# Moving the turns of q and k of later batches into the tail of the period before

## The chip, the cores and the metric

The kernel runs on one core of one Trainium2 chip. Its metric is the device time of one execution in microseconds; the time before is the median of three runs.

## The reference

Three layers follow each other on float32 data, for 4 batches of 576 positions and 512 columns.

1. Attention over 8 heads of 64 columns. Heads 0 to 3 look at the last 32 positions, heads 4 to 7 at every fourth of the last 128.
2. A mixture of four causal attention heads ("experts"), each with its own projections `wq`, `wk`, `wv`, `wo`; each position takes the two experts with the largest gate.
3. A mixture of eight feed-forward experts (512 to 1024 to 512, relu), with one expert per position, which may be carried on from the position before.

```python
attn = softmax(where(mask, q @ k.T / 8, -1e9)) @ v          # per head
x = attn.transpose(0, 2, 1, 3).reshape(B, S, 512)
for e in range(4):                                          # second layer
    a = softmax(causal((x @ wq[e]) @ (x @ wk[e]).T / 8))
    out += gate[e] * (a @ (x @ wv[e]) @ wo[e])
out[b, s] = p[e] * (relu(x[b, s] @ w1[e]) @ w2[e])          # third layer, e by position
```

The change touches layer 1 alone: how q and k come to stand with their 64 columns on the partitions, as TensorE needs them for the scores.

## The kernel before, in words

**Stages.** The first layer of batch 0 runs by itself (`pe_first`, `dve_first`). Then three steady periods run, a = 1, 2, 3: each does the first layer of batch a and, between its steps, the second layer of batch m = a - 1 (`pe_steady`, `act_steady`, `dve_steady`). A last period does the second layer of batch 3; routing and the third layer follow. In the profiled execution period a = 2 goes from about 121.4 to 201.2 us and a = 3 to 280.2 us, counted from the first projection of batch a - 1 to that of batch a.

**Order.** Every engine's order is written out by hand, one call after another. An engine that waits for a semaphore holds up all that stands behind it in its own list. SP issues the loads of q, k and v and the stores of the second layer's rows (`load_qk`, `load_v`, `store_y`) in one such list (the loop over `a` at L447).

**The heads.** They are taken in four pairs (`PAIRS`): 0 and 2 with the plain window (three groups of scores each), 1 and 3 with the dilated one (four groups each). `pe_scores` (L739) makes the scores of a group; `dve_mask` adds the band and takes the maximum; ScalarE makes the exponents; `dve_norm` scales them; `pe_probs` turns them, ScalarE moves them, `pe_values` multiplies with v, and `move_x` moves the result. Steps of the second layer have names that end in 2: `pe_scores2`, `dve_mask2`, `dve_sums2`, `dve_norm2`, `pe_probs2`, `pe_values2`, `move_out2`.

**q and k.** For batches 1 to 3 `load_qk` (L353) brings each pair in blocks of 32 x 32 elements, in pieces of 32 elements: eight DMAs a pair, four for q and four for k, into one of two places `raw[s]`, s = pair mod 2. `turn_qk` (L1416) turns the 32 x 32 blocks on VectorE (STREAM_TRANSPOSE), once for q and once for k, into `qT[s]` and `kT[s]`; L1428 is that of a plain pair and L1425 that of a dilated one. A turn waits for its load, and for the scores of the pair that last used the same `qT[s]`, which is a pair of the same batch for pairs 2 and 3. The load of pair i waits until pair i - 2 is turned, since both use one `raw[s]`.

**Where the turns stand.** `dve_steady` (L2030) has batch a's eight turns in period a: pair 0's at its head, pair 1's two between the first masks, pair 2's two further on, pair 3's two in the middle (L2081 and L2091), the first right ahead of `dve_sums2(3)` and `dve_norm2(3, 0)`, the second right ahead of `move_x(4)`. The end of the list is `dve_norm2(9, 0)`, `move_out2(9)`, `move_proj(a, 0)`, `dve_logits`, `move_proj(a, 2)`.

**Around it.** `pe_probs2(m, 3, 0)` needs `dve_norm2(3, 0)`; `pe_values(a, 5)` writes the bank that `move_x(4)` empties; `pe_scores2(m, 0)` at the head of a period needs the four moved projections of q and k, the last of which on VectorE is `move_proj(a, 2)`.

Of the kernel before, what the change touches and what calls it, by code (L numbers as in the profile page):

```python
# [16 lines left out]
P = 128  # L17


B, H, S, DH = 4, 8, 576, 64  # L20
# [3 lines left out]
EF, F = 8, 1024  # L24
# [8 lines left out]
QD = 48  # L33
KP, KD = QP + WINDOW, QD + WINDOW
SEQ = S // DILATION
QROW = 64
QCOLS = 2 * S
NB = 3
PAIRS = [(False, 0), (True, 2), (False, 1), (True, 3)]
QROWS = 72  # L40
JT = S // QROWS
# [19 lines left out]
XBUF = 4  # L61
# [14 lines left out]
def build(nc, q, k, v, w_gate, wq, wk, wv, wo, w_gate2, w_local, w1, w2, out, xs):  # L76
    with ExitStack() as ctx:
# [37 lines left out]
        wor = sb("wor", [P, PAIR_E, EF + 1])  # L115

        raw_all = sb("raw_all", [P, 4 * JT * 2 * DH])
        raw = [[raw_all[:, (2 * s + n) * JT * 2 * DH:(2 * s + n) * JT * 2 * DH + S] for n in range(2)] for s in range(2)]
        raw_h = [[raw_all[0:QROWS, (2 * s + n) * JT * 2 * DH:(2 * s + n + 1) * JT * 2 * DH].rearrange(
            "x (h j d) -> x h j d", h=2, j=JT) for n in range(2)] for s in range(2)]  # L120
        v_plain = sb("v_plain", [KP, S // QP, 2, DH])
        v_dil = sb("v_dil", [KD, SEQ // QD, DILATION, 2, DH])


        qT = [sb(f"qT{s}", [P, QCOLS]) for s in range(2)]
        kT = [sb(f"kT{s}", [P, S]) for s in range(2)]
        sm = [sb(f"sm{i}", [P, S]) for i in range(2)]
        pr = [sb(f"pr{i}", [P, S]) for i in range(2)]
        pt = [sb(f"pt{i}", [P, 512]) for i in range(2)]
# [83 lines left out]

        w1_fix = carve(raw_all, 0, NC, F)
        w2_fix = carve(stage_b, 0, NF, D)
        x_all = carve(qT[0], 0, XBUF, 2 * P)
        x_slot = qT[1][:, 0:2 * P]
        xT = [qT[1][:, (1 + i) * 2 * P:(2 + i) * 2 * P] for i in range(2)]
        hid = kT[0][:, 0:2 * F // PIECES_X]
        hidT = kT[1][:, 0:2 * F // PIECES_X]  # L220
        hidT_last = pr[0][:, 0:2 * F // PIECES_X]
        w2_last = raw_all[:, 0:NF * D].rearrange("x (c d) -> x c d", c=NF)
        y_all, y_last = carve(sm[0], 0, 2, DW), sm[1][:, 0:DW]
# [202 lines left out]
        @block.sync  # L426
        def _(sp):
            load_qk(sp, 0, 0)
            load_qk(sp, 0, 1)
            load_v(sp, 0, 0)  # L430
            load_qk(sp, 0, 2)
            load_v(sp, 0, 1)
            load_qk(sp, 0, 3)
            sp.dma_start(wo_sb, wo.rearrange("(x e) d n -> (e d) x n", e=2)).then_inc(router_loaded, 16)
            sp.dma_start(wr_sb[:, :, 0:EF], w_gate2.rearrange("(c p) n -> p c n", p=P)).then_inc(router_loaded, 16)
            sp.dma_start(wr_sb[:, :, EF:EF + 1], w_local.rearrange("(c p) n -> p c n", p=P),
                         allow_slow_non_contiguous=True).then_inc(router_loaded, 16)
            load_v(sp, 0, 2)
            load_v(sp, 0, 3)
            sp.dma_start(wv_sb[:, :, EA * DH:], w_gate.rearrange("(c p) n -> p c n", p=P)).then_inc(w_loaded, 16)  # L440
            for e in range(EA):
                for t, src in ((wq_sb, wq), (wk_sb, wk), (wv_sb, wv)):
                    sp.dma_start(t[:, :, e * DH:(e + 1) * DH],
                                 src[e].rearrange("(c p) n -> p c n", p=P)).then_inc(w_loaded, 16)


            for a in range(B + 1):  # L447
                m = a - 1
                if 0 < a < B:
                    load_qk(sp, a, 2)  # L450
                if 0 < a < B:
                    load_qk(sp, a, 3)
                if 0 < a < B:
                    load_v(sp, a, 2)
                if a + 1 < B:
                    load_qk(sp, a + 1, 0)
                if 0 < a < B:
                    load_v(sp, a, 3)
                if a + 1 < B:
                    load_qk(sp, a + 1, 1)  # L460
                if m >= 0:
                    store_y(sp, m, 0)
                    store_y(sp, m, 1)
                if a + 1 < B:
                    load_v(sp, a + 1, 0)
                if m >= 0:
                    store_y(sp, m, 2)
                if m >= 0:
                    store_y(sp, m, 3)
                if a + 1 < B:  # L470
                    load_v(sp, a + 1, 1)
                if m >= 0:
                    store_y(sp, m, 4)


            sp.wait_ge(table_ready, 1)

            def load_next(s, first=False):
                if not first:
                    sp.wait_ge(ffw_loaded, 32 * s)  # L480
                buf = sp.value_load(tab_i[0:1, 0, bass.ds(s, 1)], min_val=0, max_val=NBUF - 1)
                nxt = sp.value_load(tab_i[0:1, 1, bass.ds(s, 1)], min_val=0, max_val=EF - 1)
                go = sp.value_load(tab_i[0:1, 2, bass.ds(s, 1)], min_val=0, max_val=1)
                sp.wait_ge(ff_done, s + 1)
                sp.dma_start(w1_sb[:, bass.ds(buf, 1), :].rearrange("p o (c f) -> p (o c) f", c=NC),
                             w1[bass.ds(nxt, 1)].rearrange("o (c p) f -> p (o c) f", p=P),
                             cond=go).then_inc(ffw_loaded, 16)
                sp.dma_start(w2_sb[:, bass.ds(buf, 1)].rearrange("p o a (c d) -> p (o a c) d", d=D),
                             w2[bass.ds(nxt, 1)].rearrange("o (n p) d -> p (o n) d", p=P),
                             cond=go).then_inc(ffw_loaded, 16)  # L490

            used = slots_used(sp)
            load_next(0, True)
            with sp.Fori(1, used - NBUF) as s:
                load_next(s)
# [243 lines left out]
        def pe_scores(pe, b, G):  # L739
            if b is None:  # L740
                turn_over(pe, SA, 2 if G >= 6 else 0)
                return
            i, dil, g, blks = group(G)
            s = i % 2
            M, nk = ROWS, KEYS[dil]
            if g == 0 and b == 0:
                d, c = moved_uses(4 * i + 3)
                pe.wait_ge(use_moved_d, d)
                pe.wait_ge(use_moved_a, c)
                pe.wait_ge(q_zeroed, 2)  # L750
            elif g == 0:
                pe.wait_ge(qk_turned, turned_pairs(b, i))
            if b == 0:
                if G == 0:
                    pe.wait_ge(band_p_ready, 1)
                if G >= 2:
                    pe.wait_ge(masked, G - 1)
            else:
                pe.wait_ge(masked, b * GA + G)
            for m, (blk, k0) in enumerate(blks):  # L760
                q0 = blk * QUERIES[dil]
                for h in range(2):
                    rows = slice(h * DH, (h + 1) * DH)
                    last = pe.matmul(scores_bank(b, G)[h * QROW:(h + 1) * QROW, m * nk:(m + 1) * nk],  # L764
                                     qT[s][rows, q0:q0 + QROW], kT[s][rows, k0:k0 + nk], start=True, stop=True)
            last.then_inc(s_done, 1)

        def pe_probs(pe, b, G):
# [622 lines left out]
        def use_views(n):  # L1391
            bank_n = use_bank(n)[:, 0:4 * QROWS]
            i, j = divmod(n, 4)
            dil, c = PAIRS[i]
            to = (qT, kT)[j // 2][i % 2][:, 0:S]
            if dil:
                return (to.rearrange("x (r p j) -> x r p j", r=DILATION, j=2)[:, :, :, j % 2],
                        bank_n.rearrange("x (r p) -> x r p", r=DILATION))
            return (to.rearrange("x (p j) -> x j p", j=JT)[:, 4 * (j % 2):4 * (j % 2) + 4, :],
                    bank_n.rearrange("x (j p) -> x j p", j=4))  # L1400
# [15 lines left out]
        def turn_qk(dve, b, i, n):  # L1416

            s = i % 2
            if n == 0:
                dve.wait_ge(qk_loaded[s], 64 + 128 * ((b - 1) * 2 + i // 2 + 1))  # L1420

                dve.wait_ge(s_done, b * GA + ENDS[i - 2] if i >= 2 else (b - 1) * GA + ENDS[i + 2])
            to = (qT, kT)[n][s][:, 0:S]
            if PAIRS[i][0]:
                nc.vector.transpose(to.rearrange("x (r u) -> x u r", r=DILATION),  # L1425
                                    raw[s][n].rearrange("x (u r) -> x u r", r=DILATION)).then_inc(qk_turned, 1)
# [602 lines left out]

        def dve_steady(dve, m, a):  # L2030

            turn_qk(dve, a, 0, 0)
            turn_qk(dve, a, 0, 1)
            move_proj(dve_copy, dve, m, 4)
            dve_mask2(dve, m, 0, 0)
            turn_qk(dve, a, 1, 0)
            dve_mask2(dve, m, 0, 1)
            dve_mask(dve, a, 0)
            move_proj(dve_copy, dve, m, 6)
            dve_mask(dve, a, 1)  # L2040
            turn_qk(dve, a, 1, 1)
            dve_norm(dve, a, 0)
            dve_mask(dve, a, 2)
            dve_mask2(dve, m, 1, 0)
            turn_qk(dve, a, 2, 0)
            dve_mask2(dve, m, 1, 1)
            dve_norm(dve, a, 1)
            move_proj(dve_copy, dve, m, 8)
# [2 lines left out]
            dve_gates(dve, m, 1)  # L2051
            dve_gates(dve, m, 2)
            dve_gates(dve, m, 3)
            turn_qk(dve, a, 2, 1)
            dve_mask(dve, a, 4)
            dve_norm(dve, a, 2)
            move_x(dve_copy, dve, m, a, 0)
# [20 lines left out]
            move_proj(dve_copy, dve, m, 12)  # L2078
            dve_mask2(dve, m, 3, 1)
            dve_mask(dve, a, 8)  # L2080
            turn_qk(dve, a, 3, 0)  # L2081
            dve_sums2(dve, m, 3)
            dve_norm2(dve, m, 3, 0)
            dve_norm2(dve, m, 3, 1)
# [3 lines left out]
            dve_norm(dve, a, 6)  # L2088
            dve_sums2(dve, m, 4)
            dve_norm2(dve, m, 4, 0)  # L2090
            turn_qk(dve, a, 3, 1)  # L2091
            move_x(dve_copy, dve, m, a, 4)
            dve_mask2(dve, m, 5, 0)
            dve_mask2(dve, m, 5, 1)
# [38 lines left out]
            move_y(dve_copy, dve, m, 2)  # L2133
            move_x(dve_copy, dve, m, a, 12)
            dve_norm2(dve, m, 9, 0)
            move_out2(dve_copy, dve, m, 9)
            move_proj(dve_copy, dve, a, 0)
            dve_logits(dve, m)
            move_proj(dve_copy, dve, a, 2)

# [277 lines left out]
        def _(dve):  # L2418

            for t in qT:  # L2420
                dve.memset(t[:, S:S + QROW - QD], 0.0).then_inc(q_zeroed, 1)
            dve_first(dve, 0)
            for b in range(B):
                if b + 1 < B:
# [129 lines left out]
```

## Time and profile before

| what | us |
|---|---|
| median of 3 runs | 658.74 |
| lowest and highest of them | 657.64, 661.32 |
| the profiled execution | 655.86 |
| its span | 654.0 |

The span runs from the first to the last instruction that the profile has; 1.86 us of the execution lie around it. Times of rows are counted from the span's start. Where a row of the order of time ends in square brackets, the engine stood idle for so long before it, and the arrow names what ended the wait. TensorE's matmuls overlap, and their ends are modelled.

### The profile page before, as it was taken

How to read it: one execution, taken by the hardware profiler on the slowest of the kernel's cores; microseconds unless marked ns; L12 is line 12 of the kernel's file. 1: busy time of each engine (PE TensorE's matmuls, PEld its weight loads, DVE VectorE, ACT ScalarE, POOL GpSimd, SP SyncE). 2: the span in 40 equal slices, each digit the busy share in tenths (PEclk: the TensorE clock that was granted, in tenths of full speed). 3: DMA queues.
4: the chain of work that ended last, by engine and by line, in shares of the span. 5: the costliest groups of instructions: out<-in, count | busy, mean ns of one | idle time of the engine just before them, and what ended most of it. 6: DMA issues, size and time to landing. Idle time of an engine off the chain costs nothing.

```text
span 654.0 us, 23428 instructions
## 1 busy us (share of the span) xinstructions
PE 638.4 (98%) x8713; PEld 427.0 (65%) x8713; DVE 406.8 (62%) x1039; ACT 383.4 (59%) x902; POOL 217.9 (33%) x225
## 2 busy tenths in 40 slices
PE   9999999999999999999999999999999999999996
PEld 7887766777577666776575656666666666666663
DVE  4856997279972798714658865555555555555553
ACT  5852677327872378714541456667667666766672
POOL 4410001000010000100003656667566556666663
PEclk9999999999999999999999999999999999999999
DMA  7796227442183411400107117441441881111110
GB/s 188 168 213 140 48 42 200 128 73 41 31 233 88 74 30 44 155 13 4 38 34 278 38 34 283 164 170 48 167 158 36 288 295 37 36 42 32 38 39 22
DMA packets 116135, 68.49 MB, mean 105 GB/s; under 512 B 98792, under 2 KB 99324, under 8 KB 116080
## 3 DMA queue, kind: packets, MB, share of 16 engines
q1 hardware_dynamic: 107744, 44.74, 26.0%
q0 software_dynamic: 8336, 23.03, 10.7%
q8 instruction: 33, 0.54, 0.4%
q14 instruction: 22, 0.18, 0.1%
HBM read 196.63 MB, written 10.35 MB: 316 GB/s over the span
## 4 chain that ended last, share of the span: by engine, by line
PE 58%; DVE 4%; issue 2%; SPq 0%; ACT 0%; POOL 0%; DVEq 0%; DMA 0%
PE bank L1335 21%; PE bank L1367 20%; PE bank L843 3%; PE bank L938 2%; PE bank L922 2%; PE bank L893 2%; PE bank L839 1%; PE bank L864 1%; PE bank L804 1%; PE bank L869 1%; PE bank L957 1%; PE bank L737 1%; PE bank L764 1%; PE bank L777 0%; POOL out_dram L666 0%
## 5 line engine op out<-in xcount | busy, mean ns | idle before, releaser
L653 POOL DMA_INDIRECT qT<-mixture_rows,idx x86 | 133.3, 1550 | 54.8 <-DMA qT<-mixture_rows,idx 24.9
L1335 PE MATMUL bank<-raw_all,qT 128*32 128x256 f32 x2560 | 145.6, 379 | 0.1
L1367 PE MATMUL bank<-stage_b,kT 128*32 128x256 f32 x2496 | 141.9, 379 | 1.5 <-DVE kT L2434 1.5
L1335 PEld LDWEIGHTS bank<-raw_all,qT 128*32 128x32 f32 x2560 | 83.9, 110 | 54.6 <-DVE qT L2430 0.9
L1367 PEld LDWEIGHTS bank<-stage_b,kT 128*32 128x32 f32 x2496 | 82.4, 110 | 54.0 <-DVE sm L2438 1.9
L1522 ACT COPY stage_b<-w_all 128x2048 f32 x39 | 74.2, 1903 | 33.1 <-PE bank L1367 33.1
L1522 ACT COPY raw_all<-w_sb 128x2048 f32 x40 | 76.1, 1903 | 6.6 <-DVE tab_i L2323 1.7
L1860 DVE COPY raw_all<-w_sb 128x2048 f32 x40 | 49.3, 1232 | 46.8 <-ACT qT L1806 46.0
L1860 DVE COPY stage_b<-w_all 128x2048 f32 x39 | 47.7, 1223 | 43.7 <-PE bank L1367 43.1
L666 POOL DMA_INDIRECT out_dram<-sm,idx_out x43 | 49.6, 1154 | 62.2 <-DVE sm L2438 43.4
L843 PE MATMUL bank<-stage_b,w_all 128*128 128x288 f32 x256 | 67.8, 412 | 0.0
L628 POOL COPY stage_b<-w_sb 128x576 f32<-128x576 f32 x8 | 5.5, 688 | 179.8 <-PE bank L843 129.5
L1533 ACT ACTIVATE pr<-sm,negmax_a 128x80 f32<-128x80 f32 (+1 forms) x168 | 59.9, 360 | 8.0 <-DVE negmax_a L1887 8.0
L1522 ACT COPY w_sb<-bank 128x256 f32<-128x256 f32 (+5 forms) x93 | 37.8, 420 | 33.2 <-PE bank L893 32.2
L843 PEld LDWEIGHTS bank<-stage_b,w_all 128*128 128x128 f32 x256 | 46.6, 190 | 12.5 <-issue 0.8
L1812 ACT ACTIVATE kT<-bank 128x512 f32<-128x512 f32 x41 | 24.5, 599 | 46.4 <-PE bank L1335 43.9
L605 POOL DMA_DIRECT2D w_sb<-in_moe_w_dram x12 | 6.5, 546 | 100.7 <-PE bank L938 75.8
L839 PE MATMUL bank<-w_all,stage_b 128*128 128x260 f32 (+1 forms) x192 | 39.2, 390 | 0.0
L764 PE MATMUL bank<-kT,qT 64*64 64x80 f32 (+1 forms) x672 | 37.1, 243 | 0.4
L2438 DVE TENSOR_SCALAR sm<-bank,p_slot 128x256 f32 (+1 forms) x41 | 19.8, 483 | 27.9 <-PE bank L1367 24.8
L764 PEld LDWEIGHTS bank<-kT,qT 64*64 64x64 f32 x672 | 27.6, 132 | 13.3 <-issue 11.2
L938 PE MATMUL bank<-w_all,OT 128*128 128x512 f32 (+1 forms) x96 | 34.8, 530 | 0.1
(242 smaller groups left out, 943.5 us busy)
## 6 DMA issues: line engine op xcount, KB each, us to landing
w_sb<-in_moe_w_dram SPq DMA_DIRECT2D x38, 2048.0 KB
w_all<-in_moe_w_dram SPq DMA_DIRECT2D x38, 2048.0 KB
w_sb<-in_moe_w_dram POOLq DMA_DIRECT2D x12, 512.0 KB, 4.2
w_all<-in_moe_w_dram POOLq DMA_DIRECT2D x12, 512.0 KB, 5.0
mixture_rows<-y_sb SPq DMA_DIRECT2D x16, 256.0 KB, 2.2
raw_all<-in_q_dram SPq DMA_DIRECT2D x48, 72.0 KB
raw_all<-in_k_dram SPq DMA_DIRECT2D x48, 72.0 KB
v_dil<-in_v_dram SPq DMA_DIRECT2D x42, 80.0 KB, 2.5
```

Source lines behind the costliest of these rows:

```text
L653: pool.indirect_dma_start(out=x_all[:, s % XBUF, u * P:(u + 1) * P], out_offset=None, in_=pieces_of_rows, in_offset=bass.IndirectOffsetOnA ...
L666: pool.indirect_dma_start(out=halves, out_offset=bass.IndirectOffsetOnAxis(ap=idx_out[:, s:s + 1], axis=0), in_=y_all[:, s % 2] if s + 1 < ...
L764: last = pe.matmul(scores_bank(b, G)[h * QROW:(h + 1) * QROW, m * nk:(m + 1) * nk], qT[s][rows, q0:q0 + QROW], kT[s][rows, k0:k0 + nk], st ...
L839: last = pe.matmul(to[r:r + TILE[x], 0:VW], XT[:, c, T0[x]:T0[x] + TILE[x]], wv_sb[:, c, :], start=(c == 0), stop=(c == NC - 1))
L843: last = pe.matmul(to[:, 0:PCOLS], w[:, c, x * P:(x + 1) * P], XT[:, c, half * PCOLS:(half + 1) * PCOLS], start=(c == 0), stop=(c == NC - 1))
L938: last = pe.matmul(X[r:r + nq, 0:k * P].rearrange("x (c b l) -> x c b l", c=k, b=NC), OT[:, p, T0[t]:T0[t] + nq], by_piece[:, c0:c0 + k], ...
L1335: last = pe.matmul(h[u][j * UNIT:(j + 1) * UNIT, 0:F // PIECES_X].rearrange("x (b l) -> x b l", b=NF), x[:, (u * NC + c) * UNIT:(u * NC + ...
L1367: last = pe.matmul(y[j * UNIT:(j + 1) * UNIT, 0:DW], x[:, (u * NF + n) * UNIT:(u * NF + n + 1) * UNIT], w[:, n, h * DW:(h + 1) * DW], star ...
L1522: return nc.scalar.copy(o, i)
L1533: last = nc.scalar.activation(pr4[G % 4][0:M, m * nk:(m + 1) * nk], sm4[G % 4][0:M, m * nk:(m + 1) * nk], ACT.Exp, bias=negmax[G % 4][0:M, ...
L1812: nc.scalar.activation(hid.rearrange("x (u f) -> x u f", u=2), h[:, :].rearrange("x (u f) -> x u f", u=2)[:, :, 0:F // PIECES_X], ACT.Relu ...
L1860: return nc.vector.tensor_copy(o, i)
```

## The change

`qT` and `kT` get four places instead of two, one for each pair: `qT[2]` and `qT[3]` stand in the second halves of the tensors that held `qT[0]` and `qT[1]`, `kT[2]` and `kT[3]` in the part of `raw_all` that the two raw places leave free once they lie close together. A turn then waits for the scores of its own pair in the batch before.

Batch 1 keeps its order. For batches 2 and 3 the turns of pairs 0, 1 and 2 stand in the tail of the period before: those of pairs 0 and 1 between `dve_norm2(9, 0)` and `move_out2(9)`, those of pair 2 between `move_proj(a, 0)` and `dve_logits`. The turns of pair 3 take the places of pair 1's. SP loads pairs 2 and 3 of the next batch between the stores of row blocks 2 and 3 instead of at the head of the next period. Two more small memsets at the start zero the columns behind `qT[2]` and `qT[3]`.

```diff
-QCOLS = 2 * S
+QPAD = S + QROW - QD
+QCOLS = 2 * QPAD
...
-        raw = [[raw_all[:, (2 * s + n) * JT * 2 * DH:(2 * s + n) * JT * 2 * DH + S] for n in range(2)] for s in range(2)]
+        raw = [[raw_all[:, (2 * s + n) * S:(2 * s + n + 1) * S] for n in range(2)] for s in range(2)]
...
-        qT = [sb(f"qT{s}", [P, QCOLS]) for s in range(2)]
-        kT = [sb(f"kT{s}", [P, S]) for s in range(2)]
+        q_all = [sb(f"qT{s}", [P, QCOLS]) for s in range(2)]
+        k_all = [sb(f"kT{s}", [P, S]) for s in range(2)]
+        qT = [q_all[i % 2][:, i // 2 * QPAD:(i // 2 + 1) * QPAD] for i in range(4)]
+        kT = [k_all[0][:, :], k_all[1][:, :], raw_all[:, 4 * S:5 * S], raw_all[:, 5 * S:6 * S]]
...
             for a in range(B + 1):
                 m = a - 1
-                if 0 < a < B:
+                if a == 1:
                     load_qk(sp, a, 2)
-                if 0 < a < B:
                     load_qk(sp, a, 3)
...
                 if m >= 0:
                     store_y(sp, m, 2)
+                if 0 < a and a + 1 < B:
+                    load_qk(sp, a + 1, 2)
+                    load_qk(sp, a + 1, 3)
                 if m >= 0:
                     store_y(sp, m, 3)
...
-                pe.wait_ge(q_zeroed, 2)
+                pe.wait_ge(q_zeroed, len(PAIRS))
...
-                                     qT[s][rows, q0:q0 + QROW], kT[s][rows, k0:k0 + nk], start=True, stop=True)
+                                     qT[i][rows, q0:q0 + QROW], kT[i][rows, k0:k0 + nk], start=True, stop=True)
...
-                dve.wait_ge(s_done, b * GA + ENDS[i - 2] if i >= 2 else (b - 1) * GA + ENDS[i + 2])
-            to = (qT, kT)[n][s][:, 0:S]
+                dve.wait_ge(s_done, (b - 1) * GA + ENDS[i])
+            to = (qT, kT)[n][i][:, 0:S]
...
-            turn_qk(dve, a, 0, 0)
-            turn_qk(dve, a, 0, 1)
+            if a == 1:
+                turn_qk(dve, a, 0, 0)
+                turn_qk(dve, a, 0, 1)
             move_proj(dve_copy, dve, m, 4)
             dve_mask2(dve, m, 0, 0)
-            turn_qk(dve, a, 1, 0)
+            turn_qk(dve, a, 1 if a == 1 else 3, 0)
...
-            turn_qk(dve, a, 1, 1)
+            turn_qk(dve, a, 1 if a == 1 else 3, 1)
...
-            turn_qk(dve, a, 2, 0)
+            if a == 1:
+                turn_qk(dve, a, 2, 0)
...
-            turn_qk(dve, a, 2, 1)
+            if a == 1:
+                turn_qk(dve, a, 2, 1)
...
-            turn_qk(dve, a, 3, 0)
+            if a == 1:
+                turn_qk(dve, a, 3, 0)
...
-            turn_qk(dve, a, 3, 1)
+            if a == 1:
+                turn_qk(dve, a, 3, 1)
...
             dve_norm2(dve, m, 9, 0)
+            if a + 1 < B:
+                for i in range(2):
+                    for n in range(2):
+                        turn_qk(dve, a + 1, i, n)
             move_out2(dve_copy, dve, m, 9)
             move_proj(dve_copy, dve, a, 0)
+            if a + 1 < B:
+                turn_qk(dve, a + 1, 2, 0)
+                turn_qk(dve, a + 1, 2, 1)
             dve_logits(dve, m)
             move_proj(dve_copy, dve, a, 2)
...
-                dve.memset(t[:, S:S + QROW - QD], 0.0).then_inc(q_zeroed, 1)
+                dve.memset(t[:, S:QPAD], 0.0).then_inc(q_zeroed, 1)
```

## Rows read from the trace of the kernel before

**Rows 1.** The page's part 1: busy time, share of the span, instructions of each engine.

```profile
PE 638.4 (98%) x8713; PEld 427.0 (65%) x8713; DVE 406.8 (62%) x1039; ACT 383.4 (59%) x902; POOL 217.9 (33%) x225
```

**Rows 2.** Busy time by stretch (windows), periods a = 2 and a = 3, with columns.

```profile
core 0: us, PE busy (x) PEld busy (x) DVE busy (x) ACT busy (x) POOL busy (x), PEclk, DMA share, GB/s
121.38:201.16 79.78, 78.37 (x747) 55.62 (x745) 56.07 (x188) 45.78 (x180) 3.56 (x6) 1.00 0.42 96
201.16:280.17 79.01, 76.96 (x742) 54.80 (x741) 56.20 (x188) 45.80 (x180) 4.21 (x6) 1.00 0.30 76
```

**Rows 3.** TensorE's waits, 201 to 281 us: us in total, times, longest.

```profile
PE bank L893 <- ACT w_sb L1522: 0.7, 1, 0.7
...
PE bank L804 <- ACT pt L1439: 0.2, 1, 0.2
```

**Rows 4.** TensorE in order of time, period a = 2: start, us, instructions.

```profile
124.29 2.21 PE L843 MATMUL bank<-stage_b,w_all 128*128 128x288 f32 x8
126.43 1.08 PE L938 MATMUL bank<-w_all,OT 128*64 128x256 f32 x8
...
134.17 0.49 PE L864 MATMUL bank<-stage_b 64*128 64x128 f32 x4
...
145.72 2.21 PE L843 MATMUL bank<-stage_b,w_all 128*128 128x288 f32 x8
...
153.88 0.31 PE L893 MATMUL bank<-ident,heads_out 128*128 128x128 f32 x1
154.31 0.63 PE L764 MATMUL bank<-kT,qT 64*64 64x80 f32 x12
...
164.07 0.92 PE L864 MATMUL bank<-stage_b 64*128 64x384 f32 x4
165.51 0.44 PE L893 MATMUL bank<-ident,heads_out 128*128 128x128 f32 x2 [0.53 <-DVE heads_out L1966]
...
170.40 0.56 PE L804 MATMUL bank<-pt,v_dil 80*64 80x48 f32 x12 [0.54 <-DVE w_sb L1860]
```

**Rows 5.** VectorE in order of time, the middle of period a = 2.

```profile
143.60 0.77 DVE L1428 STREAM_TRANSPOSE qT<-raw_all 128x576 f32<-128x576 f32 x1
...
149.67 0.78 DVE L1428 STREAM_TRANSPOSE kT<-raw_all 128x576 f32<-128x576 f32 x1
...
163.64 1.15 DVE L1425 STREAM_TRANSPOSE qT<-raw_all 128x576 f32<-128x576 f32 x1
...
165.04 0.73 DVE L1966 TENSOR_SCALAR heads_out<-heads_out,inv,gate 128x256 f32<-128x256 f32 x2
...
168.13 0.17 DVE L1955 TENSOR_SCALAR inv<-sums 128x2 f32<-128x2 f32 x1 [0.47 <-ACT heads_out L1546]
...
168.93 1.15 DVE L1425 STREAM_TRANSPOSE kT<-raw_all 128x576 f32<-128x576 f32 x1
169.94 0.40 DVE L1860 COPY w_sb<-bank 128x144 f32<-128x144 f32 x1
```

**Rows 6.** ScalarE in order of time: the read of an exponent's sums.

```profile
163.61 0.19 ACT L1546 ACTIVATION_READ_ACCUMULATOR heads_out<-w_sb,negmax 128x1 f32 x1
```

**Rows 7.** VectorE in order of time, the tail of period a = 1.

```profile
124.41 0.22 DVE L1860 COPY OT<-bank 128x64 f32<-128x64 f32 x1 [5.66 <-PE bank L922]
...
128.54 0.21 DVE L1973 COPY LG<-bank 128x45 f32<-128x45 f32 x1 [3.54 <-PE bank L957]
130.58 0.46 DVE L1860 COPY stage_b<-bank 128x288 f32<-128x288 f32 x1 [1.83 <-PE bank L843]
```

**Rows 8.** SP's queue in order of time: issues of q and k loads.

```profile
34.38 4.19 SPq L371 DMA_DIRECT2D raw_all<-in_q_dram  x4
...
132.41 1.97 SPq L371 DMA_DIRECT2D raw_all<-in_q_dram  x4
134.42 2.12 SPq L371 DMA_DIRECT2D raw_all<-in_k_dram  x4
```

**Rows 9.** Busy time by stretch after that load; columns as in rows 2.

```profile
138.00:138.50 0.50, 0.50 (x4) 0.44 (x3) 0.24 (x1) 0.22 (x1) 0.00 (x0) 1.00 0.00 0
```

More of the change, by code:

```diff
@@ L215, in build @@
         w2_fix = carve(stage_b, 0, NF, D)
[L216 to L220, printed above, removed]
+        x_all = carve(q_all[0], 0, XBUF, 2 * P)
+        x_slot = q_all[1][:, 0:2 * P]
+        xT = [q_all[1][:, (1 + i) * 2 * P:(2 + i) * 2 * P] for i in range(2)]
+        hid = k_all[0][:, 0:2 * F // PIECES_X]
+        hidT = k_all[1][:, 0:2 * F // PIECES_X]
         hidT_last = pr[0][:, 0:2 * F // PIECES_X]
@@ L743, in pe_scores @@
             i, dil, g, blks = group(G)
-            s = i % 2
             M, nk = ROWS, KEYS[dil]
@@ L1394, in use_views @@
             dil, c = PAIRS[i]
-            to = (qT, kT)[j // 2][i % 2][:, 0:S]
+            to = (qT, kT)[j // 2][i][:, 0:S]
             if dil:
```

## The prediction

> **What bounds the kernel now.** I read the page first: TensorE is busy for 638.4 us of a span of 654.0 us [rows 1]. An edit that touches VectorE and the SP queue can therefore win only TensorE's idle time, if the busy time is real. So I cut the span next into the periods that the change touches. The stretches a = 2 and a = 3 take 79.78 and 79.01 us; TensorE is idle for 79.78 - 78.37 = 1.41 us in the one and 79.01 - 76.96 = 2.05 us in the other, at the full clock (PEclk 1.00) [rows 2]. Of the second, 0.7 and 0.2 us end with ScalarE [rows 3], which the change does not touch. That leaves about 1.2 us in each period to be had.
>
> Then TensorE's own order of time in period a = 2 [rows 4]. Two waits are marked with VectorE as releaser: 0.53 us until 165.51, for the scaled rows that probs2(3, 0) turns, and 0.54 us until 170.40, for an attention output moved out of its bank (`move_x`). A third is too short to be marked: a group at 153.88 ends at 154.19 and the scores after it start at 154.31. The three make 1.19 us, the idle time just found. In period a = 3 the two marked ones stand again, 79.77 us later.
>
> Last, VectorE at those two places [rows 5]. At 163.64 it turns q of pair 3 (`turn_qk`, 1.15 us), and only then come the sums of probs2's rows, whose scaling starts at 165.04. At 168.93 it turns k of pair 3, and only then, at 169.94, 1.01 us after the turn's start, comes the move that TensorE awaits. So two of the eight turns stand in front of what TensorE waits for.
>
> **The change, part by part.**
>
> *Turns taken out of the middle.* In periods a = 2 and 3 four turns leave VectorE's busy middle: pair 2's two, at 143.60 and 149.67 (0.77 and 0.78 us), and pair 3's two, at 163.64 and 168.93 (1.15 us each) [rows 5]. Pair 3's go to the two places where pair 1's stood, with the same form and duration, so there nothing changes. First wait: without the turn at 163.64, VectorE is free there, but needs ScalarE's exponent sums, whose read ends at 163.61 + 0.19 = 163.80 [rows 6]. The sums start at 163.80 instead of 163.64 + 1.01 = 164.65, so TensorE's rows are ready 0.85 us earlier, more than the 0.53 us of the wait: it goes whole. Second: the move comes 1.01 us earlier, more than 0.54 us: it goes whole. Third: the scores at 154.31 follow a mask that stands behind both turns of pair 2 (1.5 us), and the 0.12 us go. Sum by the idle time as shown: 1.19 us in each of two periods, 2.4 us.
>
> *How long the waits really are.* Matmul ends are modelled: the eight matmuls at 124.29 show 2.21 us, but the next group starts 2.14 us after them, at 126.43 [rows 4]. A wait may hide some 0.07 us in that tail, three of them 0.2 us, so the upper end is 1.4 us a period, 2.8 us in all. I take the middle, 1.3 us a period, 2.6 us.
>
> *What is late next.* After the first wait the chain runs through ScalarE: VectorE waits 0.47 us for its exponents at 168.13 [rows 5]. That chain begins with a TensorE result, so it moves forward with TensorE; if ScalarE can't follow, part of the gain comes back as a wait on it. Ends: nothing given back, or all but 0.6 us a period (the first wait alone). I take nothing, since the chain starts anew at TensorE's result.
>
> *Turns put into the tail.* In the tails of periods 1 and 2, VectorE gets pair 0's and pair 1's four turns before `move_out2(9)`: 2 x 0.77 + 2 x 1.15 = 3.8 us by their durations [rows 5]. They stand in an idle stretch of 5.66 us that ends at 124.41, when TensorE delivers [rows 7]. Cost 0, with 1.8 us of cover left; without cover each us would delay the output move and the two TensorE groups that read it. Pair 2's two turns, 1.55 us, stand in the next idle stretch of 3.54 us, up to 128.54 [rows 7]. Pair 0's own two turns at the head of the next period also lay in idle time, so moving them gives nothing.
>
> *The new wait, and the SP queue.* Pair 2's turn now waits in the tail for a load that SP issues after pair 0's turn, at about 118.75 (124.41 less 5.66) + 1.55 = 120.3 us. Eight descriptor batches take 132.41 to 136.54 to issue in the kernel before [rows 8], and 138.00 to 138.50 shows no DMA traffic any more [rows 9]: at most 5.6 us from first issue to landing. So the data is there by 125.9. VectorE comes from the two copies after 124.41 (0.22 and 0.46 us) at about 125.1, waits 0.8 us, and is done by 127.5, ahead of the logits at 128.54. Behind this wait stand the copy of the logits and `move_proj(a, 2)`; the latter is wanted by `pe_scores2` at 134.17 [rows 4]. It takes 0.46 us [rows 7], the logits' 0.21, the turns 1.55: TensorE waits only if the load lands after about 132.0, 11.7 us from its first issue. The slowest issue in the trace is four in 4.19 us [rows 8], in the first period's crowd; twice that and the 1.5 us from the last issue to 138.00 make 9.9 us. So cost 0 at both ends seen, and a cost beyond them.
>
> On the SP queue two loads of about 4.1 us of issue each now stand in front of the stores of row blocks 3 and 4 and of the last v load: these go out some 8 us later. Stores wait for data here, and by the code the row buffers are next written, and the v values next used, in the middle of the following period. Pair 3's load follows pair 2's, is issued by 128.5 and landed near 130; its turn stands behind the mask of the `pe_scores2` that starts at 134.17. Cost 0. With the loads in the tail, SP's head of the next period loses the same 16 issues, so the bytes are the same.
>
> *The rest.* Two more memsets of 16 columns at the very start lie in front of the first q and k, for which VectorE waits anyway. The new places in q_all and raw_all change addresses alone. Period a = 1 keeps its order, and so does everything after attention. Cost 0.
>
> Sum: 655.86 us of the profiled execution (span 654.0 and 1.86 around it) less 2.6 is 653.3 us, 0.40% less. That execution stands 2.88 us below the median of 658.74, below all three runs shown; 658.74 x 0.9960 gives **656.1 us**.
>
> **The rivals.**
>
> *VectorE sets the pace of the whole middle.* Then each us that leaves it comes off: 0.77 + 0.78 + 2 x 1.01 = 3.6 us a period, 7.1 us, giving 651.6. For it: VectorE is busy for 56.07 of the 79.78 us [rows 2], with its idle stretches mostly in the tail, and matmul rows are pipelined, so "busy" may hide slack. Against it: the same eight matmuls show 2.21 us at 124.29, where VectorE idles, and 2.21 us at 145.72 in the middle [rows 4]; no stretching is seen. The Trainium skill, Perfetto Trace Analysis, "Identifying the Most-Contended Engine", holds that matmul busy time is no measure of headroom and that LDWEIGHTS busy time is the better one. By that rule the 55.62 us of weight loads in 79.78 us [rows 2] leave room for 7.1 us; the equal groups [rows 4] do not agree. Chance 0.12.
>
> *A wait takes the place of those removed*, on ScalarE's exponents or its moves: only the first wait's 0.6 us a period is kept, 1.2 us, giving 657.5. For it: the 0.47 us at 168.13 [rows 5] and the 0.9 us in [rows 3] show ScalarE ending last in places. Against it: the wait at 170.40 ends with a move that doesn't hang on those exponents once the turn is gone. Chance 0.20.
>
> *The tail's load comes too late* (the slower side). Pair 2's turn blocks VectorE's queue, `move_proj(a, 2)` is late and TensorE waits at `pe_scores2`. Each us of landing past 132.0 costs one us in each of two tails; the gain of 1.3 us a period is gone when it lands after 133.3, over twice the time seen. At 135 it is 3.0 us a tail, 6.0 against 2.6, giving 662.1. The Trainium skill, DMA: Bandwidth & Descriptors, "Specifications", says transfers under 512 B run below line rate with a read-modify-write. By it the 128 B pieces of this load are slow; [rows 8, 9] have it with that price already in. For this rival: in the tail, stores and a v load share the queue with it. Against it: the 11.7 us of room against 5.6. Chance 0.05.
>
> *The change doesn't do what it says*: turns are early, but some other VectorE work, such as the exponents' scaling, ends last at the same places, so time stays at 658.7. Against it, [rows 5, 6]. Chance 0.08.
>
> Forecast: 0.55.
>
> **How the numbers follow.** About 0.5% (3.3 us) is what a measurement of this kernel can tell from no change: 655.4 and 662.0 are the marks. The forecast's own range is 655.9 to 656.3 by its bounds; the spread of the runs shown, 1.1 us below and 2.6 above their median, makes it 654.8 to 658.9. It falls below 655.4 in about a quarter of its cases, 0.14; with the first rival 0.12 and a little from the second, faster 0.28. Slower: the tail rival and 0.01 of spread, 0.06. Same: 0.66. The range must reach the second and fourth rivals (658.7) and part of the first: 652.8 to 659.2 leaves out the tail rival, a half of the first, and the edges.
>
> **What would show it.** Right: TensorE's idle time falls to about 0.2 us in period 2 and 0.9 us in period 3; the waits at `L893 <- DVE heads_out` and `L804 <- DVE w_sb` remain once each, in period 1; the idle time of VectorE before `move_out2(9)` falls from 5.66 to about 2 us in two tails; each of the two periods is about 1.3 us shorter. Wrong: a new wait on ScalarE at those two lines, periods shorter by over 3 us, or `pe_scores2` at a period's head waiting for a moved projection.

## The result, and the profile after

The changed kernel takes 654.75 us in the median of 11 runs (653.87 to 657.01), the kernel before 658.74 us in 11 runs beside them. The two medians lie 3.99 us apart; the ratio taken over these runs is 0.9949, with a 95% interval from 0.9932 to 0.9966: 3.4 us less, by 2.2 to 4.5. The forecast was 656.1 us, 2.6 less.

The periods first, as in [rows 2] (busy time by stretch; length, then PE, PEld, DVE, ACT, POOL, PEclk, DMA share, GB/s):

```profile
122.41:200.76 78.35, 78.14 (x747) 55.63 (x746) 56.93 (x189) 45.67 (x180) 3.50 (x6) 1.00 0.43 98
200.76:278.38 77.62, 76.75 (x743) 54.83 (x741) 54.47 (x185) 45.66 (x180) 4.23 (x6) 1.00 0.31 77
```

Period a = 2 went from 79.78 to 78.35 us and a = 3 from 79.01 to 77.62: 1.43 and 1.39, together 2.82 us. TensorE's idle time is now 78.35 - 78.14 = 0.21 us in the one and 0.87 us in the other. What is left of it is ScalarE's, as these waits from 201 to 279 us show (the 0.2 us stands once in period a = 2 as well, where it is alone):

```profile
PE bank L899 <- ACT w_sb L1528: 0.7, 1, 0.7
PE bank L810 <- ACT pt L1445: 0.2, 1, 0.2
```

The places of the three waits of [rows 4], in TensorE's order of time of period a = 2:

```profile
154.90 0.31 PE L899 MATMUL bank<-ident,heads_out 128*128 128x128 f32 x1
155.14 0.63 PE L770 MATMUL bank<-kT,qT 64*64 64x80 f32 x12
...
164.90 0.92 PE L870 MATMUL bank<-stage_b 64*128 64x384 f32 x4
165.75 0.44 PE L899 MATMUL bank<-ident,heads_out 128*128 128x128 f32 x2
...
169.60 0.49 PE L899 MATMUL bank<-ident,heads_out 128*128 128x128 f32 x3
170.02 0.56 PE L810 MATMUL bank<-pt,v_dil 80*64 80x48 f32 x12
```

165.75 comes 0.85 us after 164.90, where 1.44 us lay between the two before; 170.02 comes 0.42 us after 169.60, where 1.04 us lay. So the two marked waits cost 0.59 and 0.62 us, a little more than the 0.53 and 0.54 us that were marked. The third, unmarked one cost 0.19 us: 155.14 comes 0.24 us after 154.90, where 0.43 us lay before. The three make 1.40 of the 1.43 us. VectorE at the place of the two marked ones:

```profile
164.66 0.17 DVE L1961 TENSOR_SCALAR inv<-sums 128x2 f32<-128x2 f32 x1
164.86 0.17 DVE L1962 RECIPROCAL inv<-inv 128x2 f32<-128x2 f32 x1
165.06 0.74 DVE L1972 TENSOR_SCALAR heads_out<-heads_out,inv,gate 128x256 f32<-128x256 f32 x2
...
168.36 0.17 DVE L1961 TENSOR_SCALAR inv<-sums 128x2 f32<-128x2 f32 x1 [0.52 <-ACT heads_out L1552]
...
169.16 0.41 DVE L1866 COPY w_sb<-bank 128x144 f32<-128x144 f32 x1
```

No turn stands among these rows. VectorE still waits for ScalarE's exponents at 168.36, for 0.52 us, and yet the move at 169.16 is in time.

The tail of period a = 1, as in [rows 7], and SP's queue beside it:

```profile
119.70 0.78 DVE L1434 STREAM_TRANSPOSE qT<-raw_all 128x576 f32<-128x576 f32 x1
120.40 0.74 DVE L1434 STREAM_TRANSPOSE kT<-raw_all 128x576 f32<-128x576 f32 x1
121.06 1.13 DVE L1431 STREAM_TRANSPOSE qT<-raw_all 128x576 f32<-128x576 f32 x1
122.04 1.13 DVE L1431 STREAM_TRANSPOSE kT<-raw_all 128x576 f32<-128x576 f32 x1
125.44 0.22 DVE L1866 COPY OT<-bank 128x64 f32<-128x64 f32 x1 [2.27 <-PE bank L928]
...
128.24 0.78 DVE L1434 STREAM_TRANSPOSE qT<-raw_all 128x576 f32<-128x576 f32 x1 [2.21 <-DMA raw_all<-in_k_dram]
128.94 0.74 DVE L1434 STREAM_TRANSPOSE raw_all<-raw_all 128x576 f32<-128x576 f32 x1
129.60 0.17 DVE L1979 COPY LG<-bank 128x45 f32<-128x45 f32 x1
```

```profile
121.16 3.22 SPq L376 DMA_DIRECT2D raw_all<-in_q_dram  x4
124.43 2.12 SPq L376 DMA_DIRECT2D raw_all<-in_k_dram  x4
126.59 2.12 SPq L376 DMA_DIRECT2D raw_all<-in_q_dram  x4
128.75 2.12 SPq L376 DMA_DIRECT2D raw_all<-in_k_dram  x4
130.92 0.50 SPq L417 DMA_DIRECT2D mixture_rows<-y_sb  x1
```

The four turns fill the idle stretch from 5.66 down to 2.27 us. Pair 2's turn does wait for its load, 2.21 us here and 0.85 us in the tail of period a = 2. The load took 7.1 us from its first issue (121.16) to the turn, and 5.7 us in the tail of period a = 2 (199.51 to 205.22). The copy of the logits still stands 7.19 us after the period's start at 122.41, where it was 128.54 - 121.38 = 7.16 us before: nothing got late by it, though here it starts straight behind the turn, with no cover left.

The profiled execution itself took 656.14 us, with a span of 654.4, 0.4 us longer than the span before. By the starts of the periods, 1.03 us were lost ahead of period a = 2 and 2.2 us behind period a = 3, against the 2.82 us won between. The last section tells what stands there.

### The profile page after: what moved, and what is told of

Read it like the earlier page. It is cut to its first block, busy times and chain, and to the rows that moved or that the text cites. A ratio compares the mean times of both kernels' runs of the same rounds, so it can differ in the third digit from the quotient of the medians.

```text
span 654.4 us, 23430 instructions
## 1 busy us (share of the span) xinstructions
PE 640.4 (98%) x8713; PEld 429.4 (66%) x8713; DVE 408.7 (62%) x1041; ACT 382.7 (58%) x902; POOL 218.1 (33%) x225
## 4 chain that ended last, share of the span: by engine, by line
PE 79%; DVE 4%; issue 2%; POOL 1%; DMA 1%; ACT 1%; SPq 0%; DVEq 0%; ACTq 0%; POOLq 0%
PE bank L1341 20%; PE bank L1373 18%; PE bank L849 8%; PE bank L944 5%; PE bank L845 4%; PE bank L899 4%; PE bank L928 4%; PE bank L770 3%; PE bank L870 3%; PE bank L810 3%; PE bank L783 2%; PE bank L875 1%; PE bank L963 1%; DMA qT<-mixture_rows,idx 1%; POOL out_dram L673 1%
## 5 line engine op out<-in xcount | busy, mean ns | idle before, releaser
L944 PE MATMUL bank<-w_all,OT 128*128 128x512 f32 (+1 forms) x96 | 36.5, 549 | 0.1
L899 PE MATMUL bank<-ident,heads_out 128*128 128x128 f32 (+1 forms) x180 | 32.7, 285 | 1.2 <-ACT w_sb L1528 0.7
L845 PEld LDWEIGHTS bank<-w_all,stage_b 128*128 128x128 f32 (+1 forms) x192 | 27.7, 172 | 7.0 <-issue 0.3
```

The lines of the kernel that those rows point to most:

```text
L845: last = pe.matmul(to[r:r + TILE[x], 0:VW], XT[:, c, T0[x]:T0[x] + TILE[x]], wv_sb[:, c, :], start=(c == 0), stop=(c == NC - 1))
L899: last = pe.transpose(turned_bank(m, h)[0:TILE[kb], n * P:(n + 1) * P], rows[c % len(rows)][:, T0[kb]:T0[kb] + TILE[kb]], ident[:, :])
L944: last = pe.matmul(X[r:r + nq, 0:k * P].rearrange("x (c b l) -> x c b l", c=k, b=NC), OT[:, p, T0[t]:T0[t] + nq], by_piece[:, c0:c0 + k], ...
```

## The experiments

Each kernel is read by its periods a = 2 and 3, whose lengths agree to 0.01 us between the two profiled executions of the changed kernel. Where a kernel was run more than ten times, its ratio to the kernel before on the same chip (658.18 us there) is given too.

**The changed kernel again**, unedited, beside its variants.

> The changed kernel once more, on the same chip as its variants. Theory: 2.8 us less than before from two periods, each 1.4 us shorter; the total differs from that only by how long TensorE's clock stays at its lower level behind the last period, in this run and in those of before. Ratio 0.993 to 0.998. If a second effect is at work beside the periods, the ratio stays at 0.995 or below even where the profiled clock is 1.00 throughout in both.

655.32 us, ratio 0.9953 (0.9923 to 0.9983).

```profile
45.24:121.81 76.57, 75.16 (x711) 53.70 (x710) 58.50 (x190) 44.53 (x177) 4.76 (x7) 1.00 0.54 120
121.81:200.15 78.34, 78.13 (x747) 55.65 (x746) 56.90 (x189) 45.66 (x180) 3.50 (x6) 1.00 0.44 98
200.15:277.77 77.62, 76.75 (x742) 54.85 (x741) 54.35 (x185) 45.67 (x180) 4.25 (x6) 1.00 0.31 77
```

The two shorter periods stand again, and both ratios' intervals hold their 2.82 us (0.43%). The medians lie 2.86 us apart here and 3.99 us in the first measurement; whether something beside the periods adds to them, these intervals can't say. In this execution nothing behind them does: from the end of period a = 3 to the end of its span (651.6) it takes 373.8 us, as the kernel before does.

**The places alone.** The four places of qT and kT stay, and the order of turns and loads is that of the kernel before:

```diff
             for a in range(B + 1):
                 m = a - 1
-                if a == 1:
+                if 0 < a < B:
                     load_qk(sp, a, 2)
...
         def dve_steady(dve, m, a):
-            if a == 1:
-                turn_qk(dve, a, 0, 0)
+            turn_qk(dve, a, 0, 0)
...
```

> The places of their own alone: qT and kT have four places and raw lies closer, but every turn and load stands in the order of the kernel before. Theory (the gain is from the turns that leave VectorE's middle): the two waits of 0.53 and 0.54 us stand in all three periods, periods a = 2 and 3 stay at 79.8 and 79.0 us, time as before, ratio 0.998 to 1.002. Rival (the new places or the earlier release of the scores help by themselves): the periods are shorter by up to 1.4 us each, ratio near 0.996.

Its periods a = 2 and 3, and TensorE's waits on VectorE from 120 to 281 us:

```profile
122.61:202.38 79.77, 78.35 (x746) 55.62 (x745) 56.05 (x188) 45.69 (x180) 3.49 (x6) 1.00 0.43 96
202.38:281.41 79.03, 76.96 (x742) 54.83 (x741) 56.07 (x188) 45.69 (x180) 4.22 (x6) 1.00 0.30 76
```

```profile
PE bank L808 <- DVE w_sb L1864: 1.1, 2, 0.5
PE bank L897 <- DVE heads_out L1970: 1.1, 2, 0.5
```

The periods are those before to 0.02 us, and both waits stand twice. The ratio of the totals, 0.9974 (0.9944 to 1.0004), takes in no change. The places make the new order possible and win nothing themselves.

**Pair 3 back in the middle**, pairs 0 to 2 still in the tail:

```diff
-            turn_qk(dve, a, 1 if a == 1 else 3, 0)
+            if a == 1:
+                turn_qk(dve, a, 1, 0)
...
-            if a == 1:
-                turn_qk(dve, a, 3, 0)
+            turn_qk(dve, a, 3, 0)
             dve_sums2(dve, m, 3)
...
```

> Pair 3's two turns go back to their old places in the middle of periods a = 2 and 3; pairs 0 to 2 stay in the tail. Theory (two turns stand right in front of what TensorE waits for): both waits come back at 0.4 to 0.6 us each, periods of 79.5 to 79.7 us and 78.7 to 78.9, so 0.1 to 0.3 us of the 1.4 us is left. Rival (VectorE's total work in the middle sets the pace): two turns of pair 2 and two of pair 1, 3.9 us, are still gone from the middle, and the periods stay at 78.4 and 77.6 us or get shorter still.

```profile
122.90:202.46 79.56, 78.28 (x747) 55.63 (x745) 56.80 (x189) 45.70 (x180) 3.50 (x6) 1.00 0.42 96
202.46:281.30 78.84, 76.90 (x743) 54.82 (x741) 54.44 (x185) 45.69 (x180) 4.23 (x6) 1.00 0.30 76
```

```profile
166.83 0.44 PE L899 MATMUL bank<-ident,heads_out 128*128 128x128 f32 x2 [0.53 <-DVE heads_out L1972]
...
171.72 0.56 PE L810 MATMUL bank<-pt,v_dil 80*64 80x48 f32 x12 [0.54 <-DVE w_sb L1866]
```

Both waits are back at their old size, and 0.2 us of the 1.4 is left, though pair 1's and pair 2's four turns, 3.9 us, are gone from the places they had in these periods. That 0.2 us is the third wait, which stood behind pair 2's turns: 0.24 us lie at its place here, as in the changed kernel. Since the loads are still in the tail, moving them wins nothing either. The sum of VectorE's work is not what counts; what stands right in front of a wait is.

**Each pair one slot earlier.** Pairs 0 and 1 in the tail, pair 2 at pair 1's places and pair 3 at pair 2's; pair 3's load goes back to the head of the period, and no turn in these periods has a marked wait for it:

```diff
-            turn_qk(dve, a, 1 if a == 1 else 3, 0)
+            turn_qk(dve, a, 1 if a == 1 else 2, 0)
...
-            if a == 1:
-                turn_qk(dve, a, 2, 0)
+            turn_qk(dve, a, 2 if a == 1 else 3, 0)
...
-            if a + 1 < B:
-                turn_qk(dve, a + 1, 2, 0)
...
```

> Only pairs 0 and 1 are turned in the tail; in periods a = 2 and 3 pair 2 takes pair 1's places and pair 3 takes pair 2's, each one place earlier than before the change. VectorE has 1.15 us twice where it had 0.77, and nothing at pair 3's old places. Theory (place counts, not the sum): the two waits of 0.53 and 0.54 us are gone, while the short one before the scores of the sixth group (0.1 to 0.2 us) grows by up to 0.7: periods of 78.6 to 79.2 and 77.9 to 78.5 us. Rival (the sum counts): 1.5 of the 3.9 us taken out are gone, so about 0.4 of 1.4 us is won, 79.2 to 79.4.

```profile
122.46:201.62 79.16, 78.43 (x746) 55.67 (x745) 56.52 (x189) 45.82 (x180) 3.51 (x6) 1.00 0.43 97
201.62:280.04 78.42, 77.05 (x743) 54.86 (x741) 53.88 (x185) 45.78 (x180) 4.33 (x6) 1.00 0.31 76
```

```profile
154.63 0.33 PE L899 MATMUL bank<-ident,heads_out 128*128 128x128 f32 x1 [0.23 <-DVE heads_out L1972]
...
156.00 0.63 PE L770 MATMUL bank<-kT,qT 64*64 64x80 f32 x12 [0.28 <-DVE negmax_a L1893]
```

79.16 us lies in the theory's range, at its upper end, and close to the rival's 79.2, so the length alone would not tell them apart. The rows do: the waits of 165 and 170 us are gone, and two others stand more than 10 us earlier, behind the longer turns. The one before the scores, where the short third wait was, had been expected; the one of 0.23 us ahead of it had not. Only 0.6 us is won, since moving a turn forward within the busy middle moves the wait with it.

**Pair 3 left out**, but for its first 32 columns:

```diff
+            if b > 1 and i == 3:
+                nc.vector.transpose(to[:, 0:UNIT], raw[s][n][:, 0:UNIT]).then_inc(qk_turned, 1)
...
```

> The changed kernel, with pair 3 of batches 3 and 4 (b = 2, 3) turned in its first 32 columns alone; the rest of that pair's q and k is left out. Some 0.9 us less for each of four turns, all in the busy part of periods a = 2 and 3. Theory (TensorE's own work is the bound there now, its waits on VectorE are gone): the periods stay at 78.3 and 77.6 us, within 0.1. Rival (VectorE still sets the pace): each gets shorter by 1 to 1.8 us.

```profile
122.31:200.66 78.35, 78.14 (x746) 55.62 (x745) 55.38 (x189) 45.72 (x180) 3.75 (x6) 1.00 0.42 98
200.66:278.29 77.63, 76.75 (x742) 54.83 (x741) 52.66 (x185) 45.68 (x180) 4.36 (x6) 1.00 0.31 77
```

VectorE is busy for 1.55 and 1.81 us less than in the changed kernel, and the periods are the same to 0.01 us. The work that went was covered by TensorE's own, and no marked wait on VectorE is left in these periods.

**The loads behind the stores**, to find where the tail's cover ends:

```diff
-                if 0 < a and a + 1 < B:
-                    load_qk(sp, a + 1, 2)
-                    load_qk(sp, a + 1, 3)
...
                 if m >= 0:
                     store_y(sp, m, 4)
+                if 0 < a and a + 1 < B:
+                    load_qk(sp, a + 1, 2)
+                    load_qk(sp, a + 1, 3)
```

> The changed kernel, with the loads of pairs 2 and 3 issued behind the stores and the v load of the tail instead of ahead of them: first issue at about 129.5 instead of 121.2 us, landing near 135. Theory (TensorE waits once the load lands after 132.0 on the scale of the kernel before, 133 on that of the changed one): VectorE stands at pair 2's turn until 135, then 1.55 us of turns and two copies, so the first scores of the second layer start some 1.5 to 3 us later in both periods' heads: stretches of 79.8 to 81.3 and 79.1 to 80.6 us, slower than before the change. Rival (the tail has cover beyond that): 78.3 and 77.6.

The periods, with the stretch from 138.0 to 141.4 us alone in the last line:

```profile
121.83:204.87 83.04, 79.85 (x747) 56.74 (x746) 56.75 (x189) 45.65 (x180) 3.50 (x6) 0.98 0.40 92
204.87:288.38 83.51, 79.55 (x742) 56.63 (x741) 54.32 (x185) 45.75 (x180) 4.22 (x6) 0.96 0.29 72
138.00:141.40 3.40, 3.40 (x12) 2.52 (x8) 1.59 (x5) 0.49 (x2) 0.00 (x0) 0.50 0.39 64
```

VectorE in the head of period a = 2, then TensorE's longest wait of the whole execution, and the eight matmuls behind the first such wait:

```profile
135.72 0.78 DVE L1434 STREAM_TRANSPOSE qT<-raw_all 128x576 f32<-128x576 f32 x1 [10.28 <-DMA raw_all<-in_k_dram]
...
140.09 1.15 DVE L1431 STREAM_TRANSPOSE qT<-raw_all 128x576 f32<-128x576 f32 x1 [1.52 <-DMA raw_all<-in_k_dram]
```

```profile
PE bank L870 <- DVE stage_b L1866: 6.1, 2, 3.1
```

```profile
138.16 3.59 PE L845 MATMUL bank<-w_all,stage_b 128*128 128x260 f32 x8
```

The place and the releaser are those of the prediction's slower rival: `pe_scores2` (L870) waits for the moved projection, 3.0 and 3.1 us in the two periods, as late as a landing near 135.7 makes it. But the price was expected too low: 4.7 and 5.9 us a period, not 1.5 to 3. What came on top is the clock. After TensorE had stood idle, its granted clock was 0.50, its level of 1.2 GHz, from 138.0 to 141.4 us, and the eight matmuls at 138.16 took 3.59 us, where the same eight take 2.02 us in the changed kernel. Against that kernel TensorE is idle for 2.98 and 3.09 us more in the two periods, and busy for 1.71 and 2.80 us more. Pair 3's load is later as well, and its turn kept VectorE idle for another 1.52 us, but no wait of TensorE came of it.

**Batch 1 as well.** Pair 0 is turned at the end of the first stage, pair 1 at the head of period a = 1, and pairs 2 and 3 ahead of the busy middle, for which SP loads them before v:

```diff
                     load_qk(sp, a + 1, 1)
+                if a == 0:
+                    load_qk(sp, 1, 2)
+                    load_qk(sp, 1, 3)
...
             move_proj(dve_copy, dve, a, 0)
+            turn_qk(dve, 1, 0, 0)
+            turn_qk(dve, 1, 0, 1)
...
-            turn_qk(dve, a, 1 if a == 1 else 3, 0)
+            turn_qk(dve, a, 2 if a == 1 else 3, 0)
             dve_mask2(dve, m, 0, 1)
+            if a == 1:
+                turn_qk(dve, a, 2, 1)
...
-            turn_qk(dve, a, 1 if a == 1 else 3, 1)
+            turn_qk(dve, a, 3, 0 if a == 1 else 1)
...
-                turn_qk(dve, a, 2, 0)
+                turn_qk(dve, a, 3, 1)
...
```

> The same for batch 1: pair 0 is turned at the end of the first stage, pair 1 at the head of period a = 1, pairs 2 and 3 at the places of pairs 1 and 2, and SP loads all four pairs ahead of v. Theory: the two waits of 0.53 and 0.54 us go from period a = 1 too, by 1.2 us, while a short wait before the scores of the sixth group may stay; total 1.2 us below the changed kernel, some 3.8 to 4.0 below before, ratio 0.993 to 0.996. Rival (the loads of the first stage are crowded and a turn waits for its load): VectorE waits at the head of period a = 1 and the period gets longer by over 1 us.

653.08 us, ratio 0.9925 (0.9903 to 0.9947): the lowest median here, below the changed kernel's 655.32 us on the same chip, though the two intervals overlap. Its period a = 1 tells more:

```profile
45.49:120.65 75.16, 74.95 (x710) 53.68 (x709) 58.85 (x190) 44.62 (x177) 4.76 (x7) 1.00 0.54 122
```

It is 75.16 us instead of the 76.57 of the changed kernel, 1.41 less, and all its idle time but 0.21 us is gone. The short wait that might have stayed is gone too, and no turn of the period has a marked wait for its load.

## Why the prediction was right

**The bound.** That only TensorE's idle time can be won held to the end: with 1.2 us of marked idle time gone the periods are 1.4 us shorter, and taking still more off VectorE (pair 3 left out) gives nothing. So the first rival, VectorE as the pace of the whole middle, is out, and with it the 7.1 us that the share of the weight loads seemed to leave. Equal groups of matmuls at 124.29 and 145.72 us in [rows 4] had spoken against it.

**The waits.** Both marked waits went whole, as worked out from [rows 5, 6], and so did the third; period a = 1, which keeps its order, still has each marked one once. The mis-sized term is "how long the waits really are": I took the middle between the marked idle time and three modelled ends of 0.07 us, 1.3 us a period. Measured were 1.43 and 1.39, the upper end. Of the 1.43, 1.20 is idle time that went (1.41 to 0.21), and 0.23 was hidden in the modelled ends of the matmuls ahead of the three waits, 0.08 each. The upper end would have given 655.9 us.

**What is late next.** Nothing was, in periods of the full change: ScalarE's chain moved forward with TensorE (168.36 instead of 168.13 lies in a period that began 1.03 us later, so it came 0.80 us earlier), and no new wait on ScalarE came. The second rival fell.

**The tail.** Cover for the four turns: 1.8 us were expected to remain, 2.27 did, since they took 3.4 us of the stretch and not the 3.8 of their durations. The new wait was expected at 0.8 us and was 2.21 and 0.85. In the first tail the load took 7.1 us and not 5.6, mostly since four of its issues took 3.22 us where [rows 8] had 1.97; so the full microsecond expected between pair 2's turns and the logits was used up there. The room up to 132.0 was big enough for that. The late loads show that the limit itself and its place were worked out rightly, and also the wait beyond it, about one us for each us of landing. What the rival on the slower side lacked is TensorE's lower clock behind such a wait, which made its price about one and a half times the wait in one period and nearly twice in the other.

**The total.** 654.75 against 656.1 us, in the range. The periods explain 2.82 of the 3.4 us, and the interval from 2.2 to 4.5 us needs no second cause. Of the 1.35 us between forecast and median the mis-sized term has 0.2; the rest lies within the spread of the runs of one kernel. The sum for a profiled execution, 653.3 us, was missed by the first one (656.14) and nearly met by the second (653.49). "Within 0.5%" had 0.66 and "faster" 0.28; the measured 0.51% lies on the mark itself, so it tells nothing for either.

## What to carry to other kernels

Where the busiest engine has few marked waits, sum them by period before costing the edit: here they were 1.2 of the 1.4 us that the edit on another engine won, and modelled matmul ends hid the rest. Work on a helper engine is worth moving only where it stands directly ahead of something awaited; taking 3.9 us out elsewhere won 0.2 us here. When a step is moved into a tail behind a new load, find the latest landing that the tail bears, and expect the price beyond it to be steeper than the delay alone: here waits of 3.0 and 3.1 us cost 4.7 and 5.9.

## What the runs showed that was not expected

The changed kernel's first profiled execution gave back most of its gain behind period a = 3, 2.2 us. These matmuls stand near the end of the second layer (TensorE in order of time), and the granted clock around them (busy time by stretch; the clock is the third number from the end):

```profile
338.96 1.51 PE L963 MATMUL bank<-wor,OT 128*128 128x9 f32 x12
340.32 3.66 PE L944 MATMUL bank<-w_all,OT 128*128 128x512 f32 x4
```

```profile
340.00:342.00 2.00, 2.00 (x7) 1.04 (x7) 1.28 (x5) 0.00 (x0) 0.00 (x0) 0.61 0.00 0
342.00:344.00 2.00, 2.00 (x5) 0.65 (x4) 1.38 (x7) 0.00 (x0) 0.00 (x0) 0.54 0.00 0
344.00:346.00 2.00, 2.00 (x18) 1.17 (x18) 0.30 (x1) 1.33 (x3) 0.00 (x0) 1.00 0.28 105
```

The granted clock falls to 0.5, the level of 1.2 GHz, behind products of 9 columns. The four matmuls at 340.32 took 3.66 us, 1.7 us more than the same four at 342.11 in the kernel before, which stand behind the same products:

```profile
342.11 1.96 PE L938 MATMUL bank<-w_all,OT 128*128 128x512 f32 x4
```

It is not the order of the turns that does it: the kernel with the places alone, whose order is that of before, had it too (3.49 us for the same four matmuls), as had those with pair 3 left out (3.56) and one slot earlier (3.17), and the changed kernel's second profiled execution did not (1.96). What makes it come or not in a given execution was not tried.

Nearly all of the 1.03 us ahead of period a = 2 was lost in the first stage. There TensorE waits 0.58 us for a load of batch 0, for which it has no marked wait in the kernel before. The second execution has that wait too, and its period a = 2 begins 0.43 us later than before. Whether the change or the scatter of the loads brings it stays open. It is hardly the two new memsets, for which the prediction had no cost: VectorE stands idle for over 5 us behind them, before and after.
